# First batch's loads, exponentials, products and low parts in another order; both pairs' last expert tiles scored together, raw copy on VectorE

**Profiler page.** One profiled execution on the slowest core, in us unless ns is written; L12 is line 12 of the kernel. 1 busy time (PEld: TensorE's weight loads), 2 busy tenths in 40 slices (PEclk: granted clock), 3 DMA queues, 4 the chain that ended last, 5 costly groups with the idle time before them and its releaser, 6 DMA issues.

```text
span 547.6 us, 12305 instructions
## 1 busy us (share of the span) xinstructions
PE 534.5 (98%) x5042; PEld 476.4 (87%) x5042; DVE 330.0 (60%) x679; ACT 269.3 (49%) x692; POOL 230.1 (42%) x285
## 2 busy tenths in 40 slices
PE   8899898999999999999999999999999999999997
PEld 6789898998669999999767999999966899999765
DVE  4789959613578984920559885771256785630551
ACT  4888463223764543322574543422367463422574
POOL 6668764311444652430244554233034564330250
PEclk8999999999999999999999999999999999999999
DMA  8994120210013202201002120000000200000002
GB/s 285 322 359 119 42 76 7 74 34 1 2 34 99 78 2 78 79 1 34 2 1 88 45 78 11 25 1 1 2 2 1 86 2 1 2 1 1 1 1 87
DMA packets 8935, 29.62 MB, mean 54 GB/s; under 512 B 1200, under 2 KB 1200, under 8 KB 8880
## 3 DMA queue, kind: packets, MB, share of 16 engines
q1 hardware_dynamic: 6256, 24.12, 14.2%
q10 hardware_dynamic: 2624, 4.72, 2.7%
HBM read 24.12 MB, written 4.72 MB: 53 GB/s over the span
## 4 chain that ended last, share of the span: by engine, by line
PE 84%; ACT 4%; DVE 4%; POOL 4%; DMA 1%; issue 1%; SPq 0%; POOLq 0%; DVEq 0%; ACTq 0%
PE MM L564 22%; PE MM L565 20%; PE MM L566 20%; PE OA L725 4%; PE TR L704 3%; PE SC L676 3%; PE OA L552 3%; PE SC L521 2%; PE TR L537 2%; PE MM L670 2%; DMA qkT<-in_qk 1%; POOL k_lo L1397 1%; ACT c_prob L911 1%; POOL wv_lo L1434 1%; POOL prob L1368 1%
## 5 line engine op out<-in xcount | busy, mean ns | idle before, releaser
L1397 POOL TENSOR_TENSOR k_lo<-ring,k_hi 128x288 fp32r<-128x288 f32 x64 | 56.2, 881 | 78.2 <-ACT k_hi L888 78.2
L1425 POOL TENSOR_SCALAR c_prob<-c_prob,c_inv,gates 128x512 f32<-128x512 f32 (+3 forms) x64 | 38.4, 607 | 109.6 <-DVE c_inv L1261 109.6
L564 PE MATMUL MM<-k_hi,wv_hi 128*128 128x288 f32 x256 | 76.2, 298 | 2.0 <-POOL wv_lo L1434 1.9
L564 PE MATMUL MM<-act_hi,wk_hi 128*128 128x288 f32 x256 | 77.5, 303 | 0.0
L565 PE MATMUL MM<-k_lo,wv_hi 128*128 128x288 f32 x256 | 75.5, 295 | 0.0
L565 PE MATMUL MM<-act_lo,wk_hi 128*128 128x288 f32 x256 | 75.3, 294 | 0.0
L566 PE MATMUL MM<-k_hi,wv_lo 128*128 128x288 f32 x256 | 75.3, 294 | 0.0
L566 PE MATMUL MM<-act_hi,wk_lo 128*128 128x288 f32 x256 | 75.2, 294 | 0.0
L1193 DVE RECIPROCAL gate_r<-gate_r 128x288 f32<-128x288 f32 x32 | 62.5, 1953 | 1.1
L1146 DVE SCALAR_TENSOR_TENSOR mix<-xT,one_less,mix 128x288 f32<-128x288 f32 x64 | 51.7, 810 | 9.0 <-ACT mix L1005 8.0
L564 PEld LDWEIGHTS MM<-k_hi,wv_hi 128*128 128x128 f32 x256 | 48.0, 187 | 2.6 <-POOL wv_lo L1434 2.1
(11 more groups left out here) (183 smaller groups left out, 1378.3 us busy)
## 6 DMA issues: line engine op xcount, KB each, us to landing
qkT<-in_qk SPq DMA_DIRECT2D x16, 591.5 KB, 3.8
vn<-in_v SPq DMA_DIRECT2D x16, 432.0 KB, 4.4
out_x<-c_prob ACTq DMA_DIRECT2D x16, 224.0 KB, 2.3
raw_wk_lo<-in_w_k SPq DMA_DIRECT2D x4, 512.0 KB, 17.2
raw_wv_lo<-in_w_v SPq DMA_DIRECT2D x4, 512.0 KB, 18.7
raw_wr_lo<-in_w_r SPq DMA_DIRECT2D x2, 512.0 KB, 9.2
out_x<-c_prob ACTq DMA_DIRECT2D x4, 256.0 KB, 2.0
raw_cv_lo<-in_c_v SPq DMA_DIRECT2D x1, 520.0 KB, 18.7
```

Of the source, the lines that this page charges most:

```text
L564: nc.tensor.matmul(dst, w2[0], x2[0], start=first, stop=False)
L1397: nc.gpsimd.tensor_tensor(lo, ring[:, ITEM[u] % RING, :], hi.bitcast(fp32), ALU.subtract)\
L1425: nc.gpsimd.tensor_scalar(prob_tile(u), prob_tile(u), c_inv[:, u:u + 1], gate, ALU.mult, ALU.mult).then_inc(c_prob, 1)
```

**Old kernel.**

| what | value |
|---|---|
| time, median of three runs | 550.7 us |
| profiled execution: its own time / its span | 549.44 us / 547.6 us |
| TensorE busy | 534.5 us (98%) |
| VectorE busy | 330.0 us (60%) |
| ScalarE busy | 269.3 us (49%) |
| GpSimd busy | 230.1 us (42%) |
| TensorE busy, 0 to 30 us | 25.40 us |
| TensorE busy, 30 to 60 us | 27.42 us |
| TensorE busy, 60 to 120 us | 58.50 us |
| TensorE busy, 135 to 166 us (experts' attention of batch 0) | 30.77 us |
| TensorE busy, 513 to 547 us (experts' attention of batch 3) | 31.26 us |
| mean granted TensorE clock | 0.996 |
| chain that ended last, share on TensorE | 84% |

**Reference program.**

```python
# attention: B=4, 8 heads, S=576, D=64; heads 0-3 see rel in [0,32), heads 4-7 rel in [0,128) with rel % 4 == 0
attn = softmax(where(mask, q @ k.T / 8, -1e9)); x = (attn @ v) laid out as (B, S, 512)
# channel mix
xk = mu_k * x + (1 - mu_k) * x_prev;  xr = mu_r * x + (1 - mu_r) * x_prev      # x_prev: one row earlier
k = maximum(xk @ w_k, 0)                     # 512 -> 1024
v = (k * k) @ w_v                            # 1024 -> 512
x = sigmoid(xr @ w_r) * v
# four experts with causal attention over S, the best two of each row kept by the gate w_gate
for e in range(4):
    a = softmax(causal(x @ wq[e] @ (x @ wk[e]).T / 8))
    out += gate[e] * (a @ (x @ wv[e]) @ wo[e])
```

**Patch.** TILES gets another order: the two tiles of 64 rows, (0, 4) and (1, 4), stand side by side, and their scores are computed in one run of matmuls, with the second pair's experts put on the opposite 64 rows of the output, so that the four products use four different quarters of the array. The second pair's last tile is attended into a spare 64 columns behind the first pair's output. The raw copy of the first pair's output, now 640 columns, goes from ScalarE to VectorE. In batch 0 the second two pairs' q and k are loaded ahead of the first chunk of w_r, the FIRST_ lists are reordered, the low part of w_r's second chunk goes from GpSimd to VectorE, the low parts of the experts' weights are made at steps 25 to 29 where they were made at 16 to 19, and the first half's v products do their high-weight matmuls for two outputs before the low-weight ones.

```diff
@@ -47,9 +47,10 @@
     TC = 128
-    LAST = S - TC * (NT - 1)
+    LAST_AT = TC * (NT - 1)
+    LAST = S - LAST_AT
     SIZE = [TC] * (NT - 1) + [LAST]
-    assert 2 * LAST == TC
+    assert 2 * LAST == TC and LAST == HEAD_DIM
     EP = E // 2
@@ -69,9 +70,10 @@
     HI_STEP = [None] * 5 + [1, 1, 2, 4, 6, 13, 14, 15, 16]
-    LO_STEP = [None] * 3 + [2, 4, 0, 6, 5, 8, 9, 16, 17, 18, 19]
+    LO_STEP = [None] * 3 + [2, 4, 0, 6, 5, 8, 9, 25, 28, 28, 29]
     DVE_MAKES_LO = [n in (2, 3, 4, 7, 9, 12, 13) for n in range(len(CHUNK))]
     assert len(LO_STEP) == len(CHUNK)
+    V_CHUNK = CHUNK.index(("v", 0))
     ITEMS = 2 * (FT + KT)
@@ -98,7 +100,10 @@
-    TILES = [(0, 3), (0, 2), (0, 4), (0, 1), (0, 0), (1, 3), (1, 4), (1, 2), (1, 1), (1, 0)]
+    TILES = [(0, 3), (0, 2), (0, 4), (1, 4), (0, 1), (0, 0), (1, 3), (1, 2), (1, 1), (1, 0)]
+    BOTH_LAST = (TILES.index((0, NT - 1)), TILES.index((1, NT - 1)))
+    FIRST_PAIR_DONE = max(k for k, (pair, _) in enumerate(TILES) if pair == 0)
+    YW = S + LAST
     PAIR_TILES = len(TILES)
@@ -185,13 +190,13 @@
     FIRST_PE = [("warm", 7), (0, SCORE), (1, SCORE), (2, SCORE), ("warm", 6), (3, SCORE), (0, TURN), (0, APPLY)]
-    FIRST_PE += [(1, TURN), (2, TURN), (1, APPLY), (3, TURN), (2, APPLY), (3, APPLY), ("warm", 4)]
-    FIRST_DVE = [(0, SCORE), (1, SCORE), (0, SOFT), (2, SCORE), (1, SOFT), (2, SOFT), (3, SCORE), ("mu", 0), (3, SOFT)]
-    FIRST_DVE += [("mix", 0), ("mix", 1), ("mix", 2), ("mix", 3)]
-    FIRST_ACT = [("hi", 0), (0, EXP), (1, EXP), (2, EXP), (0, TURN), ("hi", 1), (0, APPLY), (3, EXP), (1, TURN)]
-    FIRST_ACT += [(2, TURN), (1, APPLY), ("hi", 2), (3, TURN), ("hi", 3), (2, APPLY), (3, APPLY)]
-    FIRST_ACT += [("scale", 4), ("scale", 5), ("hi", 4), ("scale", 6), ("mix_hi", 4)]
-    FIRST_POOL = [("lo", 0), (0, SOFT), (1, SOFT), (2, SOFT), ("lo", 1), (3, SOFT)]
+    FIRST_PE += [(1, TURN), (1, APPLY), (2, TURN), (3, TURN), (2, APPLY), (3, APPLY), ("warm", 4)]
+    FIRST_DVE = [(0, SCORE), (1, SCORE), (0, SOFT), (2, SCORE), (1, SOFT), (3, SCORE), ("mu", 0), (2, SOFT), (3, SOFT)]
+    FIRST_DVE += [("mix", 0), ("mix", 1), ("lo", 1), ("mix", 2), ("mix", 3)]
+    FIRST_ACT = [(0, EXP), (1, EXP), (2, EXP), ("hi", 0), (0, TURN), (3, EXP), (1, TURN), (0, APPLY), ("hi", 1)]
+    FIRST_ACT += [(1, APPLY), (2, TURN), (3, TURN), (2, APPLY), (3, APPLY)]
+    FIRST_ACT += [("scale", 4), ("hi", 2), ("scale", 5), ("masks", 0), ("scale", 6), ("hi", 3), ("mix_hi", 4), ("hi", 4)]
+    FIRST_POOL = [(0, SOFT), (1, SOFT), ("lo", 0), (2, SOFT), (3, SOFT)]
     FIRST_POOL += [("mix", p) for p in range(PAIRS)]
@@ -297,7 +302,7 @@
         assert 4 * S <= KT * S
-        y_raw = at("y_raw", [128, S], fp32, EP * S)
+        y_raw = at("y_raw", [128, YW], fp32, EP * S)
@@ -430,9 +435,9 @@
             load_qk(sp, 0, 1)
-            load_chunk(sp, 0)
             load_qk(sp, 0, 2)
             load_qk(sp, 0, 3)
+            load_chunk(sp, 0)
             load_v(sp, 0, 0)
@@ -587,12 +592,31 @@
                 parts = {0: [(0, early), (1, early), (0, range(FT - 2, FT))], 1: [(1, range(FT - 2, FT))]}
+                if (b, half) == (0, 0):
+                    early_parts = {0: [(0, early, 0), (1, early, 0), (0, early, 1), (1, early, 1),
+                                       (0, range(FT - 2, FT), 0), (0, range(FT - 2, FT), 1)],
+                                   1: [(1, range(FT - 2, FT), 0), (1, range(FT - 2, FT), 1)]}
+                    for m, items, low in early_parts.get(n, []):
+                        dst = (pe_mm_bank(pe, b, u - n + m) if 0 in items and not low else
+                               bank(MM, (u - n + m) % 2))[:, 0:HALF]
+                        for f in items:
+                            w2 = [t[:, f, m * 128:(m + 1) * 128] for t in wv2]
+                            x2 = [t[:, f * HALF:(f + 1) * HALF] for t in k2]
+                            if low:
+                                pe.wait_ge(chunk_lo["v", f // (FT // 4)], 1)
+                                last = nc.tensor.matmul(dst, w2[1], x2[0], start=False, stop=f == FT - 1)
+                            else:
+                                pe.wait_ge(chunk_hi, V_CHUNK + f // (FT // 4) + 1)
+                                pe.wait_ge(item_lo, b * ITEMS + half * (FT + KT) + f + 1 + RING)
+                                nc.tensor.matmul(dst, w2[0], x2[0], start=f == 0, stop=False)
+                                nc.tensor.matmul(dst, w2[0], x2[1], start=False, stop=False)
+                    if n in early_parts:
+                        last.then_inc(mm_full, 1)
+                        return
                 for m, items in parts.get(n, [(n, range(0, FT))]):
                     for f in items:
-                        if half == 0 and (n, m) == (0, 0) and f % (FT // 4) == 0:
-                            pe.wait_ge(chunk_lo["v", f // (FT // 4)], 1)
                         if (n, m) == (0, 0):
@@ -628,6 +652,11 @@
+        def last_side(pair, h):
+            return h if pair == 0 else 1 - h
         def score_area(k, h):
@@ -661,16 +690,22 @@
                     pe.wait_ge(c_exp, b * UNITS + TILE_UNITS[before].stop)
-            if i == NT - 1:
+            if k == BOTH_LAST[0]:
+                pe.wait_ge(c_exp, b * UNITS + TILE_UNITS[BOTH_LAST[1] - 2].stop)
                 cut = i * TC
-                both = scores_in(k)
                 for lo, hi in ((0, cut), (cut, S)):
-                    for h in range(2):
-                        nc.tensor.matmul(both[own(h), lo:hi], c_kq[own(h), 2 * pair + 1, cut:S],
-                                         c_kq[own(h), 2 * pair, lo:hi], start=True, stop=hi <= cut)
-                last = nc.tensor.matmul(both[:, cut:S], ident2[:, :, :].rearrange("p w n -> p (w n)"),
-                                        causal[0:m, 0:m], start=False, stop=True)
+                    for x in range(EP):
+                        for h in range(2):
+                            nc.tensor.matmul(scores_in(BOTH_LAST[x])[own(last_side(x, h)), lo:hi],
+                                             c_kq[own(h), 2 * x + 1, cut:S], c_kq[own(h), 2 * x, lo:hi],
+                                             start=True, stop=hi <= cut)
+                for x, one in enumerate((ident2, ident2_up)):
+                    last = nc.tensor.matmul(scores_in(BOTH_LAST[x])[:, cut:S],
+                                            one.rearrange("p w n -> p (w n)"),
+                                            causal[own(x), own(x)], start=False, stop=True)
+                    if x == 0:
+                        last.then_inc(c_scored, 1)
             else:
@@ -708,7 +743,8 @@
             if TILES[k][1] == NT - 1:
-                return cpT[k % 2][0:SIZE[j], j * TC + h * LAST:j * TC + (h + 1) * LAST]
+                at_ = j * TC + last_side(TILES[k][0], h) * LAST
+                return cpT[k % 2][0:SIZE[j], at_:at_ + LAST]
             return cpT[k % 2][0:SIZE[j], h * S + j * TC:h * S + (j + 1) * TC]
@@ -716,13 +752,14 @@
             pe.wait_ge(c_turned_out, b * UNITS + TILE_UNITS[k].stop)
-            if k == NT:
+            if k == FIRST_PAIR_DONE + 1:
                 pe.wait_ge(y_raw_out, b + 1)
+            at_ = S if k == BOTH_LAST[1] else i * TC
             for j in range(i + 1):
                     e = 2 * pair + h
-                    last = nc.tensor.matmul(OA[own(h), i * TC:i * TC + m], cv[0:SIZE[j], j, e * D:(e + 1) * D],
+                    last = nc.tensor.matmul(OA[own(h), at_:at_ + m], cv[0:SIZE[j], j, e * D:(e + 1) * D],
                                             probs_turned(k, h, j), start=(j == 0), stop=(j == i))
@@ -771,13 +808,16 @@
-                if 0 < k < PAIR_TILES - 2:
+                if 0 < k < PAIR_TILES - 2 and k + 2 != BOTH_LAST[1]:
                     pe_scores(pe, b, k + 2)
+                if k == BOTH_LAST[0]:
+                    pe_attend(pe, b, k - 1)
                 for u in TILE_UNITS[k]:
                     pe_scores(pe, b, 2)
-                else:
+                elif k != BOTH_LAST[0]:
                     pe_attend(pe, b, k - 1)
@@ -924,20 +964,16 @@
-        def act_y_raw(act_, b):
-            act_.wait_ge(c_attended, b * PAIR_TILES + NT)
-            nc.scalar.activation(y_raw[:, :], OA[:, 0:S], ACT.Copy).then_inc(y_raw_out, 1)
         def act_y_hi(act_, b, pair):
                 act_.wait_ge(y_raw_out, b + 1)
-                nc.scalar.activation(k2[0][:, 0:S], y_raw[:, :], ACT.Copy).then_inc(y_hi, 1)
+                nc.scalar.activation(k2[0][:, 0:S], y_raw[:, 0:S], ACT.Copy)
+                nc.scalar.activation(k2[0][:, S + LAST_AT:2 * S], y_raw[:, S:YW], ACT.Copy).then_inc(y_hi, 1)
                 return
             act_.wait_ge(c_attended, (b + 1) * PAIR_TILES)
-            nc.scalar.activation(k2[0][:, S:2 * S], OA[:, 0:S], ACT.Copy).then_inc(y_hi, 1)
+            nc.scalar.activation(k2[0][:, S:S + LAST_AT], OA[:, 0:LAST_AT], ACT.Copy).then_inc(y_hi, 1)
@@ -954,6 +990,9 @@
             for what, n in PROJECTIONS:
```

(34 more changed lines are left out.)

**After the run.** About level: a run takes 0.33% less time than it did.

The changed kernel took 548.91 us (median of six, 548.51 to 550.11) beside 550.99 us (550.03 to 552.18) for the kernel before on the same chip: a ratio of 0.9967, 95% interval 0.9953 to 0.9982, or about 1.8 us less. The forecast was 5.5 us less. They are not the quotients of the two medians and differ from them by up to 0.0012 (0.7 us), so gains are told by the ratio unless two medians are named.

A forecast was written before the change was run, and what follows sets the result against it. TensorE was taken to bound the kernel nearly everywhere. 550.7 less 4.0 (experts), 1.3 (low parts later) and 0.7 (start) gave 544.7 us; allowing for new waits, 545.2 us was forecast, range 542.5 to 549.0 us.

The forecast's parts named there:

- 4.0 in the experts' stages: Experts' attention, all four batches: joint scores, tile order and raw copy off ScalarE save net 1.0 us each, 4.0 us.
- 2.0 in batch 0: Batch 0: 1.3 us less from low parts made later, 0.7 us less from the earlier loads, nothing from the v products.
- 0.5 kept back: Whole kernel: the sum gave 544.7 us, but 545.2 us was said, since new waits would eat some of the gain.
- Batch 0, the v products: Batch 0's v products: the 1.9 us wait for wv_lo mostly changes its name, held by GpSimd's k squared low part; counted nothing.
- Batch 0, the low parts made later: Batch 0: experts' low parts made later free VectorE and GpSimd during the 1.5 us wait for probabilities; minus 1.3 us.
- Batch 0, the start: Batch 0's start: the 1.4 us DMA wait ends earlier, but weight conversions are only pushed behind the attention; minus 0.7 us.
- The joint run of scores: Experts' last tiles: two tiles share one run on four quarters of the array, removing about 1.1 us a batch.
- The wait given back: Experts' second last tile: it waits until the first one's transposes are copied out, a short score filling in; 0.2 us back.
- The strongest rival: Adjacent last tiles leave TensorE waiting every batch, and batch 0 loses 1 us: about 553.5 us; slower by over 0.2% 0.07.

**Why the prediction was wrong.**

The forecast was 545.2 us from 550.7, a gain of 5.5 us made of 4.0 in the experts' stages, 2.0 in batch 0, and 0.5 kept back. Measured were 548.91 beside 550.99 us, a gain of about 1.8 us (ratio 0.9967, 95% interval 0.9953 to 0.9982; gains below are by such ratios where no second time stands beside them). The direction was right, the size three times too large; 548.91 us is 0.1 us inside the slow end of the stated range.

**The main cause: batch 0 gained nothing.** With batch 0's changes alone the kernel took 551.32 us beside 551.43, a ratio of 1.0008 (0.9995 to 1.0021), where 2.0 us less had been said. The experts' change alone took 548.77 beside 551.19 us (0.9944, 0.9928 to 0.9960), 3.1 us less. So the whole gain is the experts', and batch 0's changes took about 1.3 us of it back (0.9967 for 0.9944).

**Batch 0, the v products: the step that failed.** Behind the 1.9 us wait for a low part of w_v, the forecast saw that GpSimd's low part of the sixth slice of k squared would hold the new order, found it needed "just as early", and counted nothing for the reordering. Alone it cost 1.2 us (552.56 beside 551.19, ratio 1.0021, 1.0004 to 1.0038), and taking it out of the changed kernel won about 1.6 us (547.92 us, 0.9938). Two things make up the cost. First, TensorE does start the sixth slice at the same time by GpSimd's work (1.34 us later in the trace of the changed kernel, in which GpSimd's work stands 1.26 us later too), but with ten matmuls done instead of fifteen: the five low-weight products of the slices before it, 0.13 us each, are still to come, and it waits 3.0 us where it waited 1.9. Those five products are 0.7 us. Second, 1.2 us behind the end of that wait the granted clock falls to half, 0.50 from 62.1 to 65.4 us. With the wait filled with products of zeros, and its end unchanged, the clock stayed at 1.00 there and the kernel took 547.39 us, so about 1.5 us is the clock's. The two together are the 2.2 us by which the changed kernel's trace is longer there (43.5 us from the first exponential to gate_r of the first half to that of the second, 41.3 before). The remedy was one number: with GpSimd making the slice's low part before the weight's, the kernel takes 546.50 us. The forecast treated a wait as its own length; the price of this wait on TensorE was its length and the half clock behind it.

**Batch 0, the low parts made later: mechanism right, size wrong.** 1.3 us was counted for the wait for the next batch's probabilities, and 1.8 us came. But 0.4 us was lost before the half's end, and 0.7 us ahead of the experts, where the work now stands. Alone this change gained 0.4 us (550.86 beside 551.19; 0.9993, 0.9980 to 1.0007), too little to be told from none. Leaving GpSimd's two low parts at the old steps and moving only VectorE's kept the 1.8 us and returned the 0.7; what costs the 0.4 us is open.

**Batch 0, the start: counted 0.7 us, none seen alone.** It measured 551.03 beside 551.19 us (0.9993, 0.9981 to 1.0005); the interval doesn't exclude the 0.7 us. TensorE's wait for the third pair's q and k goes, but a wait of 1.1 us for ScalarE's first gate exponential comes. What the start does win is the clock: with the slice's low part made first, 19 of 20 executions of four kernels with the new start had a mean granted clock of 1.0, and one of six with the old start, which took 547.28 us where the new one took 546.50. But at a mean of 1.0 the start alone took 550.3 to 550.6 us (four of twelve executions), and the kernel before 549.6 to 550.0 at 0.999 and 1.0 (six of 75), so there may be a loss of its own beside it. That was not tested further.

**The experts: mechanism right, term too large.** The joint run of scores saves 1.2 us, as said: both tiles end in 1.3 us instead of 2.5. The reason given was weaker than it looked: it set 0.029 us of one product against 0.14 us of another, but the first has 95 columns and the second 288 on average, so it is 0.30 against 0.49 ns a column. Of the 1.2 us, 0.75 reaches the end of the stage, not the 1.0 counted. The wait given back was said to be for copying the first tile's transposes, 0.2 us. It was for the second tile's scaling, 0.3 us: VectorE takes the second maximum 2.0 us after the first began (143.92 and 141.92 us), because it first waits 0.9 us for the first tile's exponential to invert its sum. Taking both maxima first is an obvious remedy that no run tried, and what takes the rest of the difference is open.

**A loss that no term held.** With the experts' change, VectorE and GpSimd stand 0.04 to 0.08 us differently against each other in batches 1 and 2. GpSimd's low part of k squared then starts just ahead of VectorE's addition to gate_r, which takes 0.91 us for 0.30, and TensorE waits 0.5 us behind it, twice. With batch 0's changes alone the two start together, as before, and the addition takes 0.30 us. Adding 0.15 us of zeros to TensorE's work in each batch, on top of the slice's low part first, put that order back and made the kernel 0.85 us faster (545.65 from 546.50). The Trainium skill, "Advanced Engine Details and Errata", section "VectorE Performance Modes", says that GpSimd shares VectorE's second port and that GpSimd's instructions and VectorE's two-port ones block each other. The trace of the kernel without the added zeros agrees: the addition at 186.84 us ends 0.17 us after GpSimd's operation of 186.79 to 187.58 us.

**The strongest rival** put 1.6 us of new waits against 1.1 saved in every experts' stage, and 1 us lost to low parts in batch 0, for 553.5 us. The first did not happen: GpSimd's scaling of the first tile was ready by the time TensorE had done the work moved in front, and only 0.3 us of wait shows before the second tile's transposes. The second did (0.4 and 0.7 us), behind the 1.8 us won.

**The base.** The trace of the kernel before was of an execution of 549.44 us, without the half clock behind its own 1.9 us wait. Other kernels with that wait (the experts' part alone, the low parts alone) show it, 1.3 and 1.55 us more at the first exponential to gate_r of the second half. Of 75 executions of the kernel before recorded beside the runs, 12 took less than 550 us and the other 63 took 550.5 us or more. So that trace most likely hid a cost that most executions pay; which stretches they have isn't recorded.

**What to carry to other kernels.**

When a reordering makes one operand's need earlier, check the producer's queue in the same sum: the new consumer order paid only once the producer's order was turned with it, and neither alone did. Count also what the new order leaves to do behind the wait. A wait of 2 to 3 us on TensorE can cost more than its length, since the clock may be at half behind it (1.5 us more here); harmless products in it tell the two apart, and help if it can't be removed. When unchanged stages shift by a few tenths, look for a VectorE operation that starts within 0.1 us of a GpSimd one, as this addition did, and try a shift before believing that the change reaches there.

**What the runs showed of the hardware.**

- TensorE's clock has two levels in the rows, and stretches at the lower one last 3.4 us (6.8 us in two traces). Behind the v products' wait one cost 1.5 us, by the filled wait; one at 10.5 to 14.5 us cost nothing that shows. Between executions of one kernel it falls or doesn't: means of 0.991, 0.994, 0.997 and 1.0 in twelve executions, and times from 547.48 to 551.74 us.
- The mean doesn't hold everything: in the changed kernel's trace 36 score matmuls took 1.85 us at 10.70 us and 1.03 us at 15.33 us, with a granted clock of 1.00 in the rows of both. In the trace of the kernel with the filled wait, whose start is the same, they took 1.03 us from 7.05 us on. The Trainium skill, "TensorE: Matmul & The Clock Gate", Part 1, says that the rise from the slow pace to the fast one under sustained matmuls varies by 500 ns between runs; these two traces differ by far more.
- 64x64 products in four quarters of the array overlap for 512 columns too: sixteen instructions and two masks in 1.3 us, where eight and one took 1.27 us.
- A start order 0.05 us apart decides whether a 0.30 us VectorE addition takes 0.91 us: it did wherever GpSimd's low part of k squared started 0.04 to 0.08 us ahead, and not where both started together.
